# Low-rank start-up matmuls placed one iteration earlier in the tail loop

## The diff under test

On ScalarE and VectorE the blocks that prepare the last stage go from the head of iteration t to the foot of iteration t-1. On TensorE, where they stood at the foot of the iteration already, the spread matmul goes from iteration 14 to 13, and the low-rank matmuls go from iterations 16, 17 and 18 to 15, 16 and 17. The matmul's semaphore waits go with them.

```diff
--- before.py
+++ after.py
@@ -680,24 +680,24 @@
             copy_u(0)
             copy_u(1)
             for t in range(TU + 1):
-                if t == 14:
-                    v_hi(0, 0)
-                    act.wait_ge(late_lo, 3)
-                    copy_g(0)
-                if t == 15:
-                    split_g(0)
-                if t == 20:
-                    act.wait_ge(hid_free, 4)
-                    u2_whole_hi(0, TP, 0, slice(0, GW))
-                if t == 21:
-                    u2_half_hi(0, 0, 0, slice(0, GW))
-                    u2_half_hi(0, 0, 1, slice(0, GW))
                 if t >= 1:
                     copy_vt(t - 1)
                 if t + 2 < TU:
                     copy_u(t + 2)
                 if 0 <= t - 3 < 9:
                     late_copy(t - 3)
+                if t == 13:
+                    v_hi(0, 0)
+                    act.wait_ge(late_lo, 3)
+                    copy_g(0)
+                if t == 14:
+                    split_g(0)
+                if t == 19:
+                    act.wait_ge(hid_free, 4)
+                    u2_whole_hi(0, TP, 0, slice(0, GW))
+                if t == 20:
+                    u2_half_hi(0, 0, 0, slice(0, GW))
+                    u2_half_hi(0, 0, 1, slice(0, GW))
 
 
             def unit_act(i, p, last, first=False):
@@ -998,17 +998,6 @@
             evacuate(NS - 1)
             split_u(1)
             for t in range(TU + 1):
-                if t == 15:
-                    v_lo(0, 0)
-                if t == 16:
-                    g_lo(0)
-                if t in (17, 18, 19):
-                    add_low_rank(0, 0, 0, t - 17, 6, slice(0, GW))
-                if t == 21:
-                    u2_whole_lo(0, 0, 0, slice(0, GW))
-                if t == 22:
-                    u2_half_lo(0, 0, 0, 0, slice(0, GW))
-                    u2_half_lo(0, 0, 0, 1, slice(0, GW))
                 if t < TU:
                     g, p = TAIL[t]
                     for o in range(TP):
@@ -1036,6 +1025,16 @@
                     w1_lo(1)
                 if t == 14:
                     w1_lo(3)
+                    v_lo(0, 0)
+                if t == 15:
+                    g_lo(0)
+                if t in (16, 17, 18):
+                    add_low_rank(0, 0, 0, t - 16, 6, slice(0, GW))
+                if t == 20:
+                    u2_whole_lo(0, 0, 0, slice(0, GW))
+                if t == 21:
+                    u2_half_lo(0, 0, 0, 0, slice(0, GW))
+                    u2_half_lo(0, 0, 0, 1, slice(0, GW))
 
             def unit_dve(i, p, last, first=False):
                 def relu_lo(f):
@@ -1215,16 +1214,16 @@
                     transposes(t - 1)
                 if t >= 2:
                     gather(t - 2)
-                if t == 14:
+                if t == 13:
                     pe.wait_ge(spread_loaded, 16)
                     spread_g(0)
-                if t == 16:
+                if t == 15:
                     pe.wait_ge(gs_l, 1)
                     pe.wait_ge(vs_l, 1)
-                if t in (16, 17, 18):
-                    if t > 16:
-                        pe.wait_ge(bank_out, t - 16)
-                    low_rank(0, t - 16, 6)
+                if t in (15, 16, 17):
+                    if t > 15:
+                        pe.wait_ge(bank_out, t - 15)
+                    low_rank(0, t - 15, 6)
             gather(TU - 2)
             transposes(TU - 1)
             gather(TU - 1)
```

## The program it belongs to

```python
# x: 4 x 4224 x 192, the result of a 7-tap softmax-weighted causal convolution
theta = x @ w_theta
y = w_tok_r @ (x * cos(theta)) + w_tok_i @ (x * sin(theta))     # over the 4224 tokens
u = x + y
x = u + maximum(u @ w_ch, 0)                                    # "mix"
h = (x.T @ U @ V).T                                             # rank 32 over the tokens
u = x + h
out = u + maximum(u @ w_ch1, 0) @ w_ch2                         # 192 -> 768 -> 192
```

## Where the time went without the edit

| | |
|---|---|
| Median of three runs | 2801.51 us (2800.57 to 2802.42) |
| The profiled execution: its time | 2801.51 us |
| Its span in the profile | 2799.7 us |
| TensorE (PE) busy | 2745.6 us, 98% |
| VectorE (DVE) busy | 2170.6 us, 78% |
| ScalarE (ACT) busy | 1015.1 us, 36% |
| Mean granted TensorE clock | 0.993 |
| Tail loop, mix matmuls on line 1210 | from 2183.4 to 2304.3 us |

### One profiled run, no edit

How to read it: one execution, slowest core, us unless ns; L and a number is a source line. 1 busy time by engine, 2 the same in 40 slices (tenths; PEclk the granted TensorE clock), 3 DMA queues, 4 the chain that set the end, 5 groups by cost and what they waited for, 6 DMA issues and landing times.

```text
span 2799.7 us, 35876 instructions
## 1 busy us (share of the span) xinstructions
PE 2745.6 (98%) x14533; PEld 2650.3 (95%) x14533; DVE 2170.6 (78%) x2481; ACT 1015.1 (36%) x1373; POOL 217.7 (8%) x252
## 2 busy tenths in 40 slices
PE   5999999999999999999999999999999999999999
PEld 4889999999999999999999999999999999999999
DVE  7888878878888788788788887896766885666665
ACT  4333333333333333333333333333322444333433
POOL 4000100101101001010011010010100000000000
PEclk8999999999999999999999999999999999999999
DMA  6757757758668667677586686775773000100000
GB/s 173 173 132 192 182 158 194 177 170 208 154 188 191 150 197 183 167 186 178 171 218 153 180 196 151 196 179 156 195 173 94 34 3 20 39 28 30 28 30 34
DMA packets 102372, 396.40 MB, mean 142 GB/s; under 512 B 10656, under 2 KB 28736, under 8 KB 102080
## 3 DMA queue, kind: packets, MB, share of 16 engines
q0 software_dynamic: 31680, 143.29, 29.4%
q1 hardware_dynamic: 70528, 250.83, 25.3%
HBM read 355.15 MB, written 38.93 MB: 141 GB/s over the span
## 4 chain that ended last, share of the span: by engine, by line
PE 92%; DVE 5%; issue 1%; DMA 1%; ACT 1%; SPq 0%; DVEq 0%; ACTq 0%
PE bank L1162 22%; PE bank L1163 22%; PE bank L1161 22%; PE bank L1256 2%; PE bank L1260 2%; PE bank L1259 2%; PE bank L1257 2%; PE bank L1258 2%; PE bank L1113 2%; PE bank L1241 1%; PE bank L1244 1%; PE bank L1243 1%; PE bank L1245 1%; PE bank L1242 1%; PE bank L1210 1%
## 5 line engine op out<-in xcount | busy, mean ns | idle before, releaser
L1161 PE MATMUL bank<-w_h,z_op 128*128 128x424 f32 (+1 forms) x3465 | 1235.7, 357 | 8.5 <-DVE z_op L835 4.7
L1162 PE MATMUL bank<-w_l,z_op 128*128 128x424 f32 (+1 forms) x3465 | 1232.4, 356 | 0.0
L1163 PE MATMUL bank<-w_h,z_op 128*128 128x424 f32 (+1 forms) x3465 | 1231.5, 355 | 0.0
L520 ACT ACTIVATE w_h<-w_raw 128x1272 fp32r<-128x1272 f32 x385 | 487.4, 1266 | 1152.1 <-PE bank L1163 1051.7
L1161 PEld LDWEIGHTS bank<-w_h,z_op 128*128 128x128 f32 x3465 | 653.4, 189 | 26.7 <-DVE z_op L835 5.0
L1162 PEld LDWEIGHTS bank<-w_l,z_op 128*128 128x128 f32 x3465 | 653.0, 188 | 16.6
L1163 PEld LDWEIGHTS bank<-w_h,z_op 128*128 128x128 f32 x3465 | 652.8, 188 | 15.5
L840 DVE TENSOR_TENSOR w_l<-w_raw,w_h 128x1272 fp32r<-128x1272 f32 x385 | 569.7, 1480 | 57.0 <-ACT w_h L520 56.9
L490 POOL DMA_DIRECT2D w_raw<-in_w_tok x220 | 193.4, 930 | 1899.7 <-DVE w_l L840 1342.3
L870 DVE TENSOR_TENSOR Y<-Y,bank 128x1272 f32<-128x1272 f32 (+1 forms) x110 | 162.1, 1474 | 135.3 <-PE bank L1163 130.2
L1043 DVE SCALAR_TENSOR_TENSOR hid_l<-bank,hid_h 128x384 fp32r<-128x384 f32 x264 | 144.5, 557 | 152.5 <-ACT hid_h L714 149.2
(11 more groups left out here) (120 smaller groups left out, 2982.1 us busy)
## 6 DMA issues: line engine op xcount, KB each, us to landing
w_raw<-in_w_tok SPq DMA_DIRECT2D x220, 636.0 KB, 4.2
w_raw<-in_w_tok POOLq DMA_DIRECT2D x220, 636.0 KB, 6.3
z_raw<-z_out SPq DMA_DIRECT2D x85, 576.0 KB, 6.6
z_out<-zf SPq DMA_DIRECT2D x66, 384.0 KB, 6.4
x_win<-in_xin SPq DMA_DIRECT2D x22, 585.0 KB, 6.1
out<-res SPq DMA_DIRECT2D x22, 576.0 KB, 2.8
v_raw<-in_v SPq DMA_DIRECT2D x11, 144.0 KB, 3.1
w_raw<-in_w SPq DMA_DIRECT2D x1, 1536.0 KB, 6.4
```

The costliest lines, as they stand in the source:

```text
L520: nc.scalar.activation(w_h[:, s % WRING], w_raw[:, SLOT[s]], ACT.Copy).then_inc(wh_ready, 1)
L1161: mm(o, zh, wh, start=(k == 0 and not goes_on), stop=False, skip_group_check=goes_on)
L1162: mm(o, zh, wl, start=False, stop=False, skip_group_check=goes_on)
L1163: last = mm(o, zl, wh, start=False, stop=(k == KC - 1), skip_group_check=goes_on)
```

## Measured

The edit cost 0.53% of the run time.

| | before | after |
|---|---|---|
| Median | 2801.97 us (2800.57 to 2802.48, 4 runs) | 2817.39 us (2813.03 to 2819.43, 4 runs) |
| The profiled execution: time, span | 2801.51, 2799.7 us | 2816.33, 2814.5 us |
| First to last mix matmul of the tail loop (first high part of each group) | 2183.6 to 2304.3: 120.7 us | 2183.4 to 2319.1: 135.7 us |
| Mean granted clock in that stretch | 1.00 | 0.96 |

The ratio is 1.0053, with an interval of 1.0036 to 1.0072: slower, by 15.4 us between the medians. In the two profiled executions the time grew by 14.8 us and the tail loop alone by 135.7 - 120.7 = 15.0 us, so the whole loss is there. Lines of TensorE's code have a number lower by one after the change (the mix is on 1209 to 1211, the low-rank matmul on 1192).

The account below looks back on a forecast made before the run. The prediction took TensorE, running without a gap from 2183 to 2304 us, as the bound; four new waits of 1.65, 2.85, 2.75 and 2.75 us sum to 10.0 us, in full on the path, giving 2811.5 us, range 2809.0 to 2814.0.

Parts of the forecast that it names:

- the loop is bound by TensorE: Stage from 2183 to 2304 us: TensorE runs without a gap, so a microsecond of waiting there is one of the kernel.
- only TensorE's order really changes: ScalarE and VectorE keep their instruction order; TensorE's spread and three low-rank matmuls come one iteration sooner, their producers unmoved.
- The four waits: TensorE's new waits in the tail loop: spread matmul 1.65 us, low-rank matmuls 2.85, 2.75 and 2.75; 10.0 in all.
- The way to a better time: ScalarE and VectorE run ahead while TensorE waits, halving each hole: 5 us, 2806.5; no chance of its own given.
- The step that failed: Four holes of up to 2.9 us in 30 might lower TensorE's granted clock; thought unlikely, no microseconds added.
- the upward risk: Granted clock, 0.59 in 40 to 60 us with TensorE 10.88 of 20 us busy, might fall behind the holes too.
- That premise: TensorE stays over two thirds busy around the four holes, so a lower granted clock is unlikely.

## Review

### Why the direction was right and the time too low

The kernel took 15.4 us more (2801.97 to 2817.39 us), and the tail loop alone 15.0 in the profiled executions. The main cause is that TensorE, which before had waited there once, 0.6 us, and for something else, now waits four times for ScalarE and VectorE, which costs 10.4 us. The second is that its granted clock falls to half after three of the four holes: 4.7 us in the profiled execution.

- That the loop is bound by TensorE, and that only TensorE's order really changes, held. The two other engines have the same order of instructions in both kernels. A wait put on TensorE came out in full: with the first low-rank matmul alone moved, the loop grew by 4.5 us, 3.0 for the hole and 1.5 for the clock.
- The four waits were forecast as 1.65, 2.85, 2.75 and 2.75 us, 10.0 in all, each as the distance from where a matmul became due to where its producer ended. The rows give 1.63, 2.84 and 2.73, so these terms were rounded up, by 0.1 us in the sum. They cost 1.66, 2.99, 2.87 and 2.88 us, 10.4 in all. The profile's own waits are shorter (9.5 us in all) because they start only where the record of the last matmul ends. With the three longer holes filled by extra matmuls, so that the clock stayed at 1.00, the loop grew by 10.3 us, and the kernel took 2810.78 us. That is 0.7 us from the forecast of 2811.5, for a kernel without the clock's part.
- The way to a better time, that ScalarE and VectorE run ahead while TensorE waits and the holes shrink by half, did not happen. From the first transpose of the iteration to the end of the work that the matmul waits for it took 3.66 us for the spread matmul, 4.86 for the first low-rank matmul and 4.75 for the second, before the change and after it alike. The prediction was right that this work follows the same iteration's transposes in the order of its engine.
- The step that failed is the one on the clock. The prediction read from the start of the kernel that the granted clock falls when TensorE is about half busy (0.59), named it as the upward risk, and put it at nothing in the sum because the engine would stay over two thirds busy. That premise held: from the first hole to the end of the last, TensorE was busy for 28.02 of 37.60 us, three quarters (2259.60 to 2297.20 us in the trace after the change). The clock fell all the same. Behind each hole of 2.6 to 2.7 us the mix matmuls started 0.32 us apart instead of 0.17, for 3.2 to 3.5 us. That is nearly 1.6 us for each of the three holes, almost half as much again as the holes themselves, and the range, which ended at 2814.0, left it out.
- That it is the idle engine and not the moved work was shown twice: with the holes filled and the same order, no slow matmul; with three holes of 3.0 to 3.1 us put in iterations 5, 6 and 12 and nothing moved, slow stretches behind all three and a loop longer by 15.7 us.
- The two rates go with the two levels of TensorE's clock, 2.4 and 1.2 GHz: where the granted clock was 1.00, matmuls of 384 columns started 0.17 us apart, and where it was 0.50, 0.32 us. The Trainium skill, "TensorE: Matmul & The Clock Gate", section "What's actually happening", states that an idle array is clocked at the lower level and a busy one at the higher, and that one and the same kernel starts with more slow matmuls in one run than in another. The traces agree on the two levels. Of the variation they show something near it, in the middle of the kernel: the hole of 1.61 us ahead of the spread matmul had slow matmuls behind it in one trace and none in two others. No kernel was traced twice.

The last two waits are a matter of VectorE's order, which the trace after the change shows and no run tested. The addition that frees the bank needs the low-rank matmul, whose record ends at 2277.00 us. VectorE was idle then, until 2278.10:

```profile
2278.10 0.56 DVE L1006 SCALAR_TENSOR_TENSOR Y<-bank,Y 128x384 f32<-128x384 f32 x1 [1.61 <-PE bank L1211]
```

The addition takes 0.55 us and came only at 2286.24, where its place in the order is, behind the low parts of the transposed unit and of unit t+2. The edit moved the text of these blocks to another iteration and left their place in the order as it was.

Open is how the loss varies over executions. The runs after the change spread over 6.4 us (2813.03 to 2819.43). The shortest lies 11.1 us above the median before, hardly more than the holes cost, and the longest 17.5. That fits a clock loss that differs each time, but only one execution of each kernel was traced, and the kernel before spreads too, over 4.3 us in 22 runs. In the six traces, one of each kernel, the tail loop began between 2182.2 and 2184.6 us, while the part behind its last mix matmul took 495.4 us in each, so some of the spread arises ahead of the loop.

### What to carry to other kernels

Where an engine is the limit and has no gap, moving its consumer ahead of its producer only buys a wait. Read each wait from the trace, as the distance from where the consumer becomes due to the producer's end, and ask whether the producer stands in its engine's order where it could start earlier; moving its block from the head of one iteration to the foot of the one before changes nothing. On TensorE, price a hole at more than its length: in the traces here a hole of 2.6 to 3.1 us cost 1.5 to 2.9 us more in clock, even in a stage that stayed busy on average. If such a wait can't be avoided, work that is due anyway should stand in it; the extra matmuls here kept the clock up, though as work that nobody needs they left the waiting itself in place.

### What was not expected of the hardware

A wait of 2.6 us between stretches of dense matmuls was enough for a fall of the granted clock from 1.00 to half, and even one of 1.61 us was, in one of three traces. After the hole TensorE did not start slow in every case: in the trace after the change the first six mix matmuls started 0.17 to 0.18 us apart (2276.83 to 2277.71), and only then did the rate halve, while with the first low-rank matmul alone moved, and so the same hole, they were slow from the second on. So the slow stretch isn't tied to the first matmul behind the wait. And stretches of different length followed much alike holes: in one execution 6.2 us behind a hole of 3.01 us and 3.5 us behind the next, of 3.00.
